# Two of six triangular inversions: 32x32 on VectorE before, 16x16 on VectorE and put together on TensorE after

## The chip, the cores and the metric

The kernel runs on one core of a Trainium2 chip. The metric is the device time of one execution in microseconds (us), from the first to the last instruction with what the launch adds around them. Below, PE is TensorE, DVE is VectorE, ACT is ScalarE, POOL is GpSimd and SP is SyncE.

## The reference

```python
def _attn_ref(q, k, v, beta):                     # B=4, H=8, S=768, D=48
    k_n = k / (np.linalg.norm(k, axis=-1, keepdims=True) + 1e-06)
    state = np.zeros((B, H, D, D))
    for t in range(S):
        kt, vt, bt = (k_n[:, :, t], v[:, :, t], beta[:, :, t, None])
        y[:, :, t] = np.einsum('bhd,bhde->bhe', q[:, :, t], state)
        v_old = np.einsum('bhde,bhd->bhe', state, kt)
        state = state + bt[:, :, :, None] * np.einsum('bhd,bhe->bhde', kt, vt - v_old)
    return y

x = _attn_ref(...)            # as (B*S, H*D) = (3072, 384)
x = g1(x @ w_in1) @ w_out1    # d_ff = 2048, g1 piecewise quadratic
x = g2(x @ w_in2) @ w_out2    # g2(h) = h * clip(h + 3, 0, 6) / 6
```

## The kernel before, in words

The recurrence over time is cut into chunks of C = 64 steps. Inside a chunk the update needs the inverse of a lower triangular 64x64 matrix, identity plus scaled key products, for each of 32 batch-heads. A group g is two chunks of all batch-heads: NU = 32 units of two 64x64 matrices each, stacked on the 128 partitions. There are NG = 6 groups, and each is worked through in GQ = 4 steps q (two slabs of four head pairs each).

The inverse of a group is built in two layers:

- **32x32 blocks, DVE.** PE computes the key products (`gram`, L335), ACT copies their diagonal 32x32 blocks to `KD` (L635) and the lower left blocks to `KO` (L641). DVE transposes `KD` so that each of the 128 blocks (32 units, four quadrants) lies along one partition (`Nb`, L832), scales it by `gam` (L841) and runs forward substitution: for each of 31 columns one multiply (L861) and one add (L865), each waiting for the one before. Then it scales (L843) and transposes the result back to the layouts that PE wants: `XH` (L846, and two more copies of it, L852 and L854) and `TH` (L850). For group 0 each multiply and add is cut in two halves that overlap (`invert_first`, L888 and L892).
- **The lower left 32x32 block of each 64x64 matrix, PE and ACT.** `first_cross_a` and `first_cross_b` (L393, L405) for group 0, `cross_a` and `cross_b` (L420, L433) for each later step, with ACT copying the results (L660 and L668, L675 and L684).

Order of work. The start phase has group 0 alone: keys, key products, norms, inverse. While DVE inverts, PE runs 90 filler matmuls on the identity (`keep_busy`, L565). Then come the four steps of group 0, whose PE work is `update_product` (L452), `output_and_state` (L473, L476), `state_product` (L363), `transpose_y` (L486 to L489) and the key products of group 2. After them the first MLP starts on tile 0, while steps 4 to 23 of the recurrence are woven into it. Its work comes in units that alternate: a hidden unit (nine matmuls of 128x512, L505 to L507, then a gate on ACT and DVE) and a projection unit (nine matmuls, L520 to L525), which waits for the gate. `LEAD` = 12 units go before step 4; `place` says at which units each later step's parts stand. On DVE the inversion of group g+1 is filled in between gates (`fill_share`, `fill_at`), by a table of costs. POOL scales values (L1119), squares keys (L1100), masks products (L1083), zeroes `Tb` (L1089) and splits the weights (L1123).

The order in which each engine runs its instructions is written out by hand: `chain_tensor`, `chain_scalar`, `chain_vector`, `chain_gpsimd`, `chain_sync`.

Of the kernel before, what the change touches and what calls it, by code (L numbers as in the profile page):

```python
# [27 lines left out]
INV = 65  # L28
SPARE = 2 * PW
LEAD = 12  # L30


def gated_delta_then_two_mlps(nc, gram_in, chain_in, k_block, beta, consts, w_mlp1, w_mlp2, out):
# [10 lines left out]
    with ExitStack() as ctx:  # L44
# [33 lines left out]
        mask = cb("mask", [128, C])  # L78
        kg = [cb(f"kg{i}", [128, 2 * NP * C]) for i in range(2)]
# [4 lines left out]
        KD = cb("KD", [128, NU, HC])  # L84
# [20 lines left out]
        prod = cb("prod", [128, 264])  # L105
        one = cb("one", [128, 2])
# [35 lines left out]
        xh_rdy, th_rdy, xt_rdy = sem("xh_rdy"), sem("th_rdy"), sem("xt_rdy")  # L142
        vn_rdy, nb_in = sem("vn_rdy"), sem("nb_in")
# [78 lines left out]

        def batches(ap, q):
# [6 lines left out]
        def chain_sync(e):  # L230
# [50 lines left out]
            e.dma_start(mask[:, :], consts[:, 128:128 + C]).then_inc(con_ld, 16)  # L281
            load_first_k(0)
# [41 lines left out]
        def chain_tensor(e):  # L324
# [59 lines left out]

            def first_cross_a():

                e.wait_ge(xh_rdy, 1)
# [9 lines left out]
            def first_cross_b():  # L397
                e.wait_ge(f_sb, GQ)
                e.wait_ge(th_rdy, 1)
# [9 lines left out]
            def cross_a(q, first):  # L409
# [3 lines left out]
                if q % GQ == 0:  # L413
                    e.wait_ge(xh_rdy, g + 1)
# [10 lines left out]
            def cross_b(q):  # L425
                e.wait_ge(f_sb, q + 1)
                if q % GQ == 0:
                    e.wait_ge(th_rdy, q // GQ + 1)
# [9 lines left out]
            def update_product(q):  # L438
# [5 lines left out]
                if q % GQ == 0:  # L444
                    e.wait_ge(xt_rdy, q // GQ + 1)
# [93 lines left out]
            e.wait_ge(con_ld, 32)  # L539
# [20 lines left out]
            e.wait_ge(gram_sb, 2 * GB)  # L560

            def keep_busy(n):

                for _ in range(n):
                    e.matmul(ybank[1][:, 0:128], ident[:, :], ident[:, :], start=True, stop=True)  # L565

            keep_busy(90)
            first_cross_a()
            keep_busy(8)
            e.wait_ge(mt_raw, GQ)  # L570
            first_cross_b()
            keep_busy(8)
            for q in range(0, GQ, 2):
# [6 lines left out]
                keep_busy(4)  # L580
# [5 lines left out]
                keep_busy(8)  # L586
            e.wait_ge(gram_sb, 3 * GB)
            units_to(LEAD - 2)
# [26 lines left out]
        def chain_scalar(e):  # L615
# [12 lines left out]
            def diagonal_out(n, src):  # L628
                e.wait_ge(gram_mm, n + 1)
                if n % GB == 0:  # L630
                    e.wait_ge(nb_in, n // GB)
                u, blocks = block_of(n, src)
                for quad in range(4):
                    a, c = HC * quad, HC * (quad % 2)
                    m = e.activation(KD[a:a + HC, u, :], blocks[a:a + HC, :, c:c + HC], ACT.Copy)  # L635
# [16 lines left out]
            def masked_raw(q, src):  # L652
                e.wait_ge(kq_mm, q + 1)
                e.activation(x1_mt[:, 2 * NP * q:2 * NP * (q + 1), :], src[:, :].rearrange("p (v c) -> p v c", c=C),
                             ACT.Copy).then_inc(mt_raw, 1)

# [100 lines left out]
            masked_raw(3, Q)  # L757
            first_cross_a()
# [13 lines left out]
            norm(2)  # L772
            units_to(LEAD - 2)
# [24 lines left out]
        def chain_vector(e):  # L798
# [12 lines left out]
            STEPS = INV + OUTS  # L811

            def inv_cost(n):

                return 5 if n == 0 or n >= INV else 3 if n in (1, INV - 1) else 1

            INV_COST = sum(inv_cost(n) for n in range(STEPS))

            def inv_step(g, n):
# [7 lines left out]
                if n == 0:  # L827
                    if g:
                        e.wait_ge(gram_sb, GB * (g + 1))
                    else:  # L830
                        e.wait_ge(kd_sb, GB)
                    e.transpose(nb, KD[:, :, :].rearrange("p u j -> p j u")).then_inc(nb_in, 1)  # L832
# [11 lines left out]
                elif n >= INV:  # L844
                    if n == INV:
                        e.transpose(xh[:, :, HC:C].rearrange("p u i -> p i u"), tij).then_inc(xh_rdy, 1)  # L846
                    elif n == INV + 1:
                        if g:
                            e.wait_ge(x12_mm, GQ * g)
# [16 lines left out]
                m.then_inc(inv_own, 1)  # L866
                inv_done[0] += 1

            def half_step(j, cut):

                mid = (j + 1 + HC) // 2
                lo, hi = ((j + 1, mid), (mid, HC))[cut]
                first = 128 if cut else 0
                return lo, hi, prod[:, first:first + (hi - lo) * (j + 1)].rearrange("p (i c) -> p i c", c=j + 1)

            def invert_first():
                for n in range(2):
                    inv_step(0, n)
                for j in range(HC - 1):
                    w = j + 1  # L880
                    cuts = (0, 1) if (j + 1 + HC) // 2 > j + 1 else (1,)
                    for kind in (0, 1):
                        for cut in cuts:
                            lo, hi, pr = half_step(j, cut)
                            whole = len(cuts) == 1 or (j == 0 and kind == 0)
                            e.wait_ge(inv_own, inv_done[0] - (0 if whole else 1))
                            if kind == 0:
                                m = e.tensor_tensor(  # L888
                                    pr, Nb[:, HC * j + lo:HC * j + hi].unsqueeze(2).to_broadcast([128, hi - lo, w]),
                                    Tb[:, HC * j:HC * j + w].unsqueeze(1).to_broadcast([128, hi - lo, w]), ALU.mult)  # L890
                            else:
                                m = e.tensor_tensor(tb[:, lo:hi, 0:w], tb[:, lo:hi, 0:w], pr, ALU.add)  # L892
                            m.then_inc(inv_own, 1)
                            inv_done[0] += 1
                for n in range(INV - 1, STEPS):
                    inv_step(0, n)
# [511 lines left out]
```

## Time and profile before

| | |
|---|---|
| median of 3 runs | 1099.21 us (1098.07 to 1100.93) |
| profiled execution | 1098.34 us, span of the core 1096.6 us |
| PE busy | 94% of the span |
| DVE, ACT, POOL busy | 62%, 43%, 11% |
| mean granted TensorE clock | 0.981 |

The profile gives for each engine the busy time, for each waiting instruction what released it ("issue" where the profile shows nothing that it waited for), and the transfers. A matmul of fp32 data stands in the records twice, as two passes, each with its weight load.

### The profile page before, as it was taken

What the parts mean: (1) busy time and instruction counts of PE and PEld (TensorE: products, weight loads), DVE (VectorE), ACT (ScalarE), POOL (GpSimd) and SP (SyncE); (2) the same over time, 40 slices, a digit from 0 to 9 for tenths busy, and PEclk for the clock granted to TensorE, in tenths of its full rate; (3) what the DMA queues carried; (4) which work ended last, traced back from release to release, by engine and by line L of the source; (5) the groups of instructions that cost most, each with busy time, mean ns of one, the idle gap of its engine ahead of it and who ended that gap; (6) DMA issues with size and microseconds to landing.
All of it is one profiled execution on the core that took longest, in us unless ns stands there. A gap on an engine that the chain in (4) does not pass through costs nothing.

```text
span 1096.6 us, 24397 instructions
## 1 busy us (share of the span) xinstructions
PE 1036.1 (94%) x10740; PEld 846.5 (77%) x10740; DVE 679.4 (62%) x1240; ACT 469.4 (43%) x892; POOL 121.3 (11%) x86
## 2 busy tenths in 40 slices
PE   6877788899999999999999999999999999999998
PEld 6866566677777877787788778888888888888886
DVE  7967869877866877677434466654544544444443
ACT  6145355355555555444444466532323233232322
POOL 1602343210000000000000034200000000000000
PEclk8988899899999999999999999999999999999999
DMA  8034555575556655555555578200000000000000
GB/s 308 1 119 172 174 171 207 161 246 169 174 162 203 182 177 163 163 166 169 160 164 164 145 251 291 63 1 1 30 0 29 1 29 1 1 29 1 29 1 29
DMA packets 43897, 129.04 MB, mean 118 GB/s; under 512 B 5264, under 2 KB 5904, under 8 KB 43792
## 3 DMA queue, kind: packets, MB, share of 16 engines
q1 hardware_dynamic: 43792, 127.48, 36.6%
q8 instruction: 85, 1.39, 0.5%
q14 instruction: 20, 0.16, 0.0%
HBM read 110.17 MB, written 17.30 MB: 116 GB/s over the span
## 4 chain that ended last, share of the span: by engine, by line
PE 84%; DVE 7%; ACT 4%; issue 2%; DMA 1%; SPq 0%; ACTq 0%; DVEq 0%
PE ybank L1249 7%; PE ybank L1244 7%; PE ybank L1245 7%; PE ybank L520 5%; PE HB L505 5%; PE HB L507 4%; PE HB L506 4%; PE ybank L521 4%; PE ybank L525 4%; PE HB L1229 3%; PE HB L1230 3%; PE HB L1231 3%; PE ybank L565 3%; PE Q L452 2%; PE Q L1229 2%
## 5 line engine op out<-in xcount | busy, mean ns | idle before, releaser
L1323 DVE SCALAR_TENSOR_TENSOR gf<-ua,ub 128x512 f32<-128x512 f32 x96 | 66.5, 692 | 196.1 <-ACT ub L1282 196.1
L520 PE MATMUL ybank<-ghi,wpair 128*128 128x512 f32 x240 | 104.7, 436 | 12.3 <-DVE ghi L986 10.3
L505 PE MATMUL HB<-xhi,wpair 128*128 128x512 f32 x240 | 98.3, 409 | 2.0 <-DVE xlo L976 2.0
L521 PE MATMUL ybank<-ghi,wpair 128*128 128x512 f32 x240 | 97.2, 405 | 0.0
L983 DVE TENSOR_TENSOR gf<-ua,HB 128x512 f32<-128x512 f32 x80 | 54.4, 679 | 68.3 <-ACT ua L721 67.7
L1328 DVE TENSOR_TENSOR glo<-gf,ghi 128x512 fp32r<-128x512 f32 x112 | 91.5, 817 | 3.9
L506 PE MATMUL HB<-xlo,wpair 128*128 128x512 f32 x240 | 93.9, 391 | 0.0
L507 PE MATMUL HB<-xhi,wpair 128*128 128x512 f32 x240 | 93.9, 391 | 0.0
L719 ACT ACTIVATE ua<-HB 128x512 f32<-128x512 f32 x80 | 47.7, 596 | 103.6 <-PE HB L507 103.3
L1281 ACT ACTIVATE ua<-HB 128x512 f32<-128x512 f32 x48 | 28.7, 598 | 141.4 <-PE HB L1231 141.4
L1244 PE MATMUL ybank<-ghi,w2hi 128*128 128x512 f32 x216 | 84.1, 389 | 0.0
L1245 PE MATMUL ybank<-ghi,w2lo 128*128 128x512 f32 x216 | 84.1, 389 | 0.0
L525 PE MATMUL ybank<-glo,wpair 128*128 128x512 f32 x240 | 69.0, 396 | 3.4 <-DVE glo L989 3.4
L520 PEld LDWEIGHTS ybank<-ghi,wpair 128*128 128x128 f32 x240 | 46.5, 194 | 28.6 <-issue 9.1
L865 DVE TENSOR_TENSOR Tb<-Tb,prod 128x31 f32<-128x31 f32 (+15 forms) x155 | 66.0, 426 | 3.5
L861 DVE TENSOR_TENSOR prod<-Nb,Tb 128x31 f32<-128x31 f32 (+15 forms) x155 | 58.8, 379 | 3.2
L1249 PE MATMUL ybank<-glo,w2hi 128*128 128x512 f32 x216 | 60.7, 389 | 0.0
L989 DVE TENSOR_TENSOR glo<-gf,ghi 128x512 fp32r<-128x512 f32 x80 | 56.6, 707 | 1.6
L525 PEld LDWEIGHTS ybank<-glo,wpair 128*128 128x128 f32 x240 | 45.7, 191 | 15.2 <-DVE glo L989 5.0
L1119 POOL TENSOR_TENSOR vn<-kc,nnat 128x384 f32<-128x384 f32 x21 | 18.0, 858 | 338.8 <-DVE Rs L960 338.8
L505 PEld LDWEIGHTS HB<-xhi,wpair 128*128 128x128 f32 x240 | 45.0, 187 | 12.7 <-issue 2.2
L1326 DVE CAST ghi<-gf 128x512 fp32r<-128x512 f32 x112 | 51.5, 460 | 3.8
(197 smaller groups left out, 2335.2 us busy)
## 6 DMA issues: line engine op xcount, KB each, us to landing
wpair<-wsplit SPq DMA_DIRECT2D x160, 384.0 KB, 3.3
kc<-chain_in SPq DMA_DIRECT2D x24, 896.0 KB, 6.4
wraw<-w_mlp SPq DMA_DIRECT2D x32, 384.0 KB, 4.7
wsplit<-wpair SPq DMA_DIRECT2D x16, 768.0 KB, 4.9
kblk<-k_block SPq DMA_DIRECT2D x6, 768.0 KB, 6.4
out_t<-x SPq DMA_DIRECT2D x6, 768.0 KB, 3.3
kg<-gram_in SPq DMA_DIRECT2D x16, 256.0 KB, 3.1
x<-gram_in SPq DMA_DIRECT2D x2, 768.0 KB, 6.2
```

The lines of the kernel that those rows point to most:

```text
L505: e.matmul(hbank[F % 2][:, :], wh[:, 0, c], xhi[x][:, k, :], start=k == 0, stop=False)
L506: e.matmul(hbank[F % 2][:, :], wh[:, 0, c], xlo[x][:, k, :], start=False, stop=False)
L507: m = e.matmul(hbank[F % 2][:, :], wl[:, 0, c], xhi[x][:, k, :], start=False, stop=k == KC - 1)
L520: e.matmul(ybank[k][:, :], wh[:, 1, c], ghi[F % 2][:, :], start=f == 0, stop=False)
L521: e.matmul(ybank[k][:, :], wl[:, 1, c], ghi[F % 2][:, :], start=False, stop=False)
L525: m = e.matmul(ybank[k][:, :], wh[:, 1, c], glo[F % 2][:, :], start=False, stop=f == NF - 1)
L865: m = e.tensor_tensor(tb[:, lo:HC, 0:w], tb[:, lo:HC, 0:w], pr, ALU.add)
L1244: e.matmul(ybank[k][:, :], wh[:, 1, c], ghi[f % 4][:, :], start=f == 0, stop=False)
L1245: e.matmul(ybank[k][:, :], wl[:, 1, c], ghi[f % 4][:, :], start=False, stop=False)
L1249: mm = e.matmul(ybank[k][:, :], wh[:, 1, c], glo[f % 4][:, :], start=False, stop=f == NF - 1)
L1323: e.scalar_tensor_tensor(gi[:, :], ua[i][:, :], 6.0, ub[i][:, :], ALU.min, ALU.mult)\
L1328: e.tensor_tensor(glo[i][:, :], gi[:, :], ghi[i][:, :].bitcast(fp32), ALU.subtract).then_inc(glo_sb, 1)
```

## The change

For groups 0 and 1 (`MERGED` = 2) DVE inverts only the two 16x16 diagonal parts of each 32x32 block (`half_step`): 15 columns, four short instructions per column, two for each part, and the parts take turns. It transposes the result once to `XH` and once to `TH`. The lower left 16x16 parts are put in by PE in three stages of 128 matmuls each (32 units, four quadrants; 32 rows by 32 columns of weights, 16 columns moved), with a copy between them:

- `merge_1` on PE, then one DVE instruction that masks and shifts the result to `Fm`
- `merge_2` on PE, then ACT copies it to `XH` (`merged_x`), which also makes the second layout of `XH` by two more copies
- `merge_t` on PE, a transpose by the identity, then ACT copies it to `TH` (`merged_t`)

```diff
+            def merge_1(g, bank):
+                e.wait_ge(x16_rdy, g + 1)
+                take(bank)
+                for u in range(NU):
+                    for a in quads:
+                        m = e.matmul(bank[a, QC * u:QC * u + QC], KD[g % 2][a, u, :], XH[g % 2][a, u, HC + QC:C],
+                                     start=True, stop=True)
+                m.then_inc(m1_mm, 1)
+            def merge_2(g, bank):
+                e.wait_ge(t16_rdy, g + 1)
+                e.wait_ge(m1_sb, g + 1)
+                for u in range(NU):
+                    for a in quads:
+                        m = e.matmul(bank[a, QC * u:QC * u + QC], TH[a, u, :], Fm[a, u, :], start=True, stop=True)
...
+            def merge_t(g, bank):
+                e.wait_ge(xm_rdy, g + 1)
...
+                        m = e.matmul(bank[a, QC * u:QC * u + QC], XH[g % 2][a, u, HC:C],
+                                     ident[a, a.start:a.start + QC], start=True, stop=True)
...
-            keep_busy(90)
+            e.wait_ge(gram_sb, GB)
+            keep_busy(8, hbank[0])
+            merge_1(0, hbank[0])
+            merge_2(0, hbank[0])
             e.wait_ge(gram_sb, 2 * GB)
+            merge_t(0, ybank[2])
             first_cross_a()
...
             e.wait_ge(gram_sb, 3 * GB)
+            for i, merge in enumerate((merge_1, merge_2, merge_t)):
+                units_to(MERGE1[i])
+                merge(1, Q)
             units_to(LEAD - 2)
```

```diff
+            def merged_x(g):
+                e.wait_ge(m2_mm, g + 1)
+                x = XH[g % 2]
+                e.activation(x[:, :, HC + QC:C], merge_bank(g)[:, :].rearrange("p (u c) -> p u c", c=QC), ACT.Copy,
+                             scale=-1.0).then_inc(xm_rdy, 1)
+                e.wait_ge(xm_rdy, g + 1)
+                for a in (0, 64):
+                    m = e.activation(x[a:a + HC, :, 0:HC], x[a:a + HC, :, HC:C], ACT.Copy)
+                m.then_inc(xtm_rdy, 1)
...
-            invert_first()
+            for n in range(steps(0)):
+                inv_step(0, n)
+            merge_1(0)
...
-                    a, b = max(GQ * g - 4.6, GQ), GQ * g - 0.9
-                    fill_share(g, min((phase - a) / (b - a), 2.0), 4)
+                    a, b = GQ * g - (5.4 if g == 2 else 4.6), GQ * g - 0.9
+                    fill_share(g, min((phase - a) / (b - a), 2.0), 18)
...
             squares(1, 0)
-            for q in range(GQ):
-                masked(q)
-            for q in range(GQ):
-                scale_v(q)
+            masked(0)
+            masked(1)
+            scale_v(1)
+            masked(2)
+            masked(3)
+            zero_tb(1)
```

With it the fill shares of group 1 rise (0.50 to 0.92 of it within the steps of group 0), `finish(1)` moves from unit 10 to unit 1, and the inversion of group 2 may begin at unit 5. `MERGE1` = (3, 5, 7) says behind how many units of tile 0 the three stages of group 1 stand. `KD` becomes two buffers. `consts` carries 17 more columns and is loaded by one more transfer.

PE's instructions between the last start product and the first `update_product`, before (`ident` is the filler; a row's count is of matmuls, two passes each):

```order
L375 MATMUL Q<-x 64x64 x16
L565 MATMUL ybank<-ident 128x128 x90
L393 MATMUL HB<-XH,KO 32x32 x64
L565 MATMUL ybank<-ident 128x128 x8
L405 MATMUL PR<-x,TH 32x32 x64
L565 MATMUL ybank<-ident 128x128 x8
```

and the same place after the change:

```order
L393 MATMUL Q<-x 64x64 x16
L618 MATMUL HB<-ident 128x128 x8
L411 MATMUL HB<-XH,KD 32x16 x128
L423 MATMUL HB<-Fm,TH 32x16 x128
L433 MATMUL ybank<-ident,XH 32x16 x128
L447 MATMUL HB<-XH,KO 32x32 x64
L618 MATMUL ybank<-ident 128x128 x8
L459 MATMUL PR<-x,TH 32x32 x64
```

82 filler matmuls are gone, and 384 small ones stand before `first_cross_a`.

DVE's instructions from the end of group 1's inversion, in units 3 to 5 of tile 0, before:

```order
L865 TENSOR_TENSOR Tb<-Tb,prod 128x31
L843 TENSOR_TENSOR Tb<-Tb,gam 128x1024
L989 TENSOR_TENSOR glo<-gf,ghi 128x512
L925 TENSOR_REDUCE ss<-ksq 128x16
L934 TENSOR_SCALAR ss<-ss 128x32
L983 TENSOR_TENSOR gf<-ua,HB 128x512
L846 STREAM_TRANSPOSE XH<-Tb 128x32x32
L986 CAST ghi<-gf 128x512
L989 TENSOR_TENSOR glo<-gf,ghi 128x512
L850 STREAM_TRANSPOSE TH<-Tb 128x32x32
```

and after the change, where group 2's inversion (L988, L997, L1016, L1020) begins among the gates from unit 5 on, and group 1's has ended before the first gate:

```order
L1114 TENSOR_TENSOR gf<-ua,HB 128x512
L988 STREAM_TRANSPOSE Nb<-KD 128x1024
L1117 CAST ghi<-gf 128x512
L1120 TENSOR_TENSOR glo<-gf,ghi 128x512
L1114 TENSOR_TENSOR gf<-ua,HB 128x512
L997 SCALAR_TENSOR_TENSOR Nb<-Nb,gam 128x1024
L1016 TENSOR_TENSOR prod<-Nb,Tb 128x31
L1117 CAST ghi<-gf 128x512
```

By step 4's `state_product` the change has 14 of group 2's 62 column instructions behind it, with the transpose and the scaling ahead of them; before, none.

## Rows read from the trace of the kernel before

**Rows 1.** Busy time by stage: us, then each engine's busy us (instructions), clock, DMA share, GB/s.

```profile
47.50:64.30 16.80, 13.10 (x331) 12.55 (x330) 14.48 (x19) 4.39 (x7) 2.51 (x3) 1.00 0.01 2
64.30:101.70 37.40, 30.09 (x728) 26.97 (x728) 26.58 (x59) 17.92 (x42) 4.38 (x3) 0.82 0.42 135
101.70:137.20 35.50, 25.27 (x92) 18.06 (x92) 28.14 (x46) 13.08 (x21) 11.86 (x7) 0.90 0.62 216
137.20:230.00 92.80, 78.29 (x1330) 61.38 (x1330) 76.57 (x130) 46.82 (x95) 27.88 (x20) 0.94 0.57 188
230.00:1096.50 866.50, 855.15 (x7743) 693.75 (x7741) 492.05 (x848) 365.24 (x672) 52.65 (x39) 1.00 0.34 104
```

**Rows 2.** Timeline, start phase: start us, us, engine, line, operation, count.

```profile
52.21 2.21 PE L393 MATMUL HB<-XH,KO 32*32 32x32 f32 x128
...
56.61 2.21 PE L405 MATMUL PR<-x,TH 32*32 32x32 f32 x128 [0.20 <-issue]
...
62.14 2.14 ACT L668 ACTIVATE XH<-PR 32x512 f32<-32x512 f32 x4
```

**Rows 3.** Timeline of DVE during group 0's inversion.

```profile
17.69 1.22 DVE L841 SCALAR_TENSOR_TENSOR Nb<-Nb,gam 128x1024 f32<-128x1024 f32 x1
...
19.46 0.32 DVE L888 TENSOR_TENSOR prod<-Nb,Tb 128x30 f32<-128x30 f32 x2
19.70 0.31 DVE L892 TENSOR_TENSOR Tb<-Tb,prod 128x30 f32<-128x30 f32 x2
...
36.20 2.56 DVE L888 TENSOR_TENSOR prod<-Nb,Tb 128x96 f32<-128x96 f32 x2
...
48.80 1.96 DVE L846 STREAM_TRANSPOSE XH<-Tb 128x1024 f32<-128x1024 f32 x1
```

**Rows 4.** Timeline of POOL in the start phase.

```profile
23.64 12.50 POOL L1100 TENSOR_TENSOR ksq<-kblk 128x768 f32<-128x768 f32 x1 [19.16 <-DMA bet<-beta_block]
36.10 5.03 POOL L1083 TENSOR_TENSOR x<-x,mask 128x512 f32<-128x512 f32 x4
...
59.19 1.47 POOL L1100 TENSOR_TENSOR ksq<-kblk 128x768 f32<-128x768 f32 x1 [14.87 <-DVE ss L925]
```

**Rows 5.** The page: busy time by engine, and the transfers of instructions (packets, MB, share).

```profile
PE 1036.1 (94%) x10740; PEld 846.5 (77%) x10740; DVE 679.4 (62%) x1240; ACT 469.4 (43%) x892; POOL 121.3 (11%) x86
...
q8 instruction: 85, 1.39, 0.5%
```

**Rows 6.** Timeline of PE, the two longest waits for "issue" in group 0's steps.

```profile
80.67 0.31 PE L363 MATMUL HB<-Sst,x 48*64 48x48 f32 x2 [4.07 <-issue]
...
93.46 0.20 PE L476 MATMUL ybank<-x,kc 64*48 64x48 f32 x1 [1.02 <-issue]
```

**Rows 7.** GB/s of all transfers in 40 slices: 90.0 to 96.0 us, then 78.0 to 82.2 us.

```profile
GB/s 0 0 0 0 0 109 0 0 0 0 0 0 0 82 55 109 259 341 423 287 164 27 0 0 0 0 0 0 0 0 0 109 0 0 0 0 0 0 0 27
GB/s 444 229 210 0 34 34 34 34 0 34 34 34 0 20 39 20 20 39 20 0 0 0 0 0 0 0 0 0 0 0 0 0 0 0 0 0 0 156 0 78
```

**Rows 8.** Timeline of PE, first MLP tile: a hidden unit's first matmul and what follows one.

```profile
101.78 0.47 PE L505 MATMUL HB<-xhi,wpair 128*128 128x512 f32 x1 [2.01 <-DVE xlo L976]
...
139.97 0.39 PE L505 MATMUL HB<-xhi,wpair 128*128 128x512 f32 x1
...
142.10 0.69 PE L433 MATMUL PR<-Fs,TH 32*32 32x32 f32 x32
```

**Rows 9.** PE's waits, 101.7 to 137.2 us: for whom, us in total, times, longest.

```profile
PE ybank L520 <- DVE ghi L986: 6.7, 3, 3.1
PE ybank L525 <- DVE glo L989: 3.4, 3, 2.0
```

**Rows 10.** PE's waits, 137.2 to 230 us.

```profile
PE Q L339 <- DVE MT L949: 4.8, 3, 2.2
PE Q L486 <- DVE Sst L969: 4.6, 2, 3.6
```

More of the change, by code:

```diff
@@ L78, in gated_delta_then_two_mlps @@
         mask = cb("mask", [128, C])
+        half = cb("half", [128, 1 + QC])
         kg = [cb(f"kg{i}", [128, 2 * NP * C]) for i in range(2)]
@@ L81, in gated_delta_then_two_mlps @@
         vn = cb("vn", [128, 2, PW])
-        KD = cb("KD", [128, NU, HC])
+        KD = [cb(f"KD{i}", [128, NU, HC]) for i in range(2)]
         KO = [cb(f"KO{i}", [128, NU, HC]) for i in range(3)]
@@ L757, in chain_scalar @@
             masked_raw(3, Q)
+            merged_x(0)
+            merged_t(0)
             first_cross_a()
@@ L810, in chain_vector, with cost @@
             OUTS = 4
[L811 to L819, printed above, removed]
+            COLS = 4 * (QC - 1)
+            def cost(g, n):
+                if g < MERGED:
+                    return 20 if n in (0, COLS + 5, COLS + 6) else 7 if n == COLS + 7 else 4 if n in (1, 2) else 2
+                return 20 if n == 0 or n >= INV else 12 if n in (1, INV - 1) else 4
@@ L823, in inv_step, with merge_1, whole_step @@
+            def merge_1(g):
+                e.wait_ge(m1_mm, g + 1)
+                if g:
+                    e.wait_ge(m2_mm, g)
+                e.scalar_tensor_tensor(Fm[:, :, :], merge_bank(g)[:, :].rearrange("p (u c) -> p u c", c=QC), half[:, 0:1],
+                                       half[:, 1:1 + QC].unsqueeze(1).to_broadcast([128, NU, QC]), ALU.mult, ALU.add)\
+                    .then_inc(m1_sb, 1)
+            def whole_step(g, n):
                 gv = gam[g % 2][:, :].unsqueeze(1).to_broadcast([128, HC, HC])
@@ L865, in inv_step @@
                         m = e.tensor_tensor(tb[:, lo:HC, 0:w], tb[:, lo:HC, 0:w], pr, ALU.add)
[L866 to L896, printed above, removed]
@@ L898, in chain_vector, with inv_step, fill_share @@
+                own_step(m)
+            def inv_step(g, n):
+                if g < MERGED:
+                    half_step(g, n)
+                else:
+                    whole_step(g, n)
             inv_at = [1, 0, 0]
-            def fill_share(g, share, most=1000):
+            def fill_share(g, share, most=10000):
                 end = inv_at[2] + most
-                while inv_at[0] == g and g < NG and inv_at[2] < min(share * INV_COST, end):
+                while inv_at[0] == g and g < NG and inv_at[2] < min(share * work(g), end):
@@ L904, in fill_share @@
                     inv_step(g, inv_at[1])
-                    inv_at[2] += inv_cost(inv_at[1])
+                    inv_at[2] += cost(g, inv_at[1])
                     inv_at[1] += 1
-                    if inv_at[1] == STEPS:
+                    if inv_at[1] == steps(g):
                         inv_at[0], inv_at[1], inv_at[2] = g + 1, 0, 0
```

167 lines of the change are left out of this document (131 added, 36 removed).

## The prediction

> **What bounds the kernel now.** I read the busy time by stage first [rows 1]. From 230 us on PE is busy 855 of 866.5 us: nothing that the change touches can shorten that part, it only starts earlier or later. So the case is decided in the first 230 us, in four stretches: the start until `XH` of group 0 is complete, at 64.28 us (the copy at 62.14, 2.14 long [rows 2]), group 0's steps until the first hidden unit at 101.78, the first ten units until `cross_a` at 137.2, and the rest of tile 0 until 230.
>
> In the start DVE's chain sets the time. Group 0's column instructions run from 18.9 to 47.5, and `first_cross_a` follows at 52.21. In the units DVE sets it again: PE waits 6.7 us for `ghi` and 3.4 for `glo` [rows 9], whose instructions stand behind group 1's inversion, and DVE is busy 28.1 of 35.5 us [rows 1]. In the rest of tile 0 PE lacks 14.5 of 92.8 us [rows 1], 9.4 of it in waits for DVE's `MT` and `Sst` [rows 10].
>
> **Term 1, the start: 0.** DVE's part gets short. The scaling is two quarters of the 1.22 us instruction [rows 3], 0.6 together, to 18.3. Then 60 column instructions of 15 to 64 elements; two of 30 elements take 0.24 us from start to start (19.46 to 19.70 [rows 3]), so 0.125 each, 7.5 in all. But POOL interferes. The squares that arrive at 23.64 took 12.5 us beside DVE, and 1.47 alone; then, once POOL had its turn, it took turns: two DVE instructions of 96 elements needed 2.56 us at 36.20, one masking of 1.26 us before each [rows 3, 4]. POOL got in when DVE's instructions had shrunk to some 92 elements, and all of the new ones are shorter. So I take it that the squares, two maskings and one scaling (1.47 + 2 x 1.26 + 0.82) get in at once and cost DVE 4.8 us; bounds are 0 and 5.3. The scaling of step 0, which moves beside the norms, costs 0.4 (0 to 0.84). With 0.6 for the last scaling and 1.96 for the transpose, PE may start `merge_1` at 18.3 + 0.4 + 7.5 + 4.8 + 0.6 + 2.0 = 33.6.
>
> What follows is PE's supply of instructions, and this decides the case. 21480 loads and matmuls in 85 packets of instructions [rows 5]: one packet holds 253, that is some 64 fp32 matmuls (128 passes). A dense run at 2.14 us per 128 passes [rows 2] empties one in 2.1 us. PE stopped twice inside a run of equal matmuls, for 4.07 and 1.02 us, waiting for nothing that the profile shows [rows 6]. A transfer of one packet stands at 90.8 us, and PE goes on at 93.46, 2.6 later; the next one is at 94.7, 1.2 after that. Likewise PE goes on at 80.67 and the next packet starts at 81.9 [rows 6, 7]. So a dense run gets a packet each 3.8 us once its stock is gone. The stall at 92.2 came some 210 passes after the run began at 87.7; so I take a stock of 225.
>
> A merge stage is 256 passes, two packets. The first costs 5.4 us from a full stock (1.9 us are waits), and those behind it find the stock low. Walking through it from 33.6: `merge_1` ends at +5.4, `Fm` is there at +6.4, `merge_2` ends at +12.9, ACT's copy at +13.7, `merge_t` ends at +20.4, `first_cross_a` at +24.1, its copy at +26.3, `first_cross_b` at +28.5, the last copy at +30.7. That is 64.3 us, against 64.28: nothing is won. PE may start 18.6 us earlier than at 52.21, but the three stages and their copies put `first_cross_a` at 54.0, and packets that come too late stretch what follows it. What makes up for it: ACT's norm of group 1 held the last copy back until 62.1 before [rows 2], 3.3 us after `first_cross_b` had ended, and now its squares come off POOL by 42.
>
> The Trainium skill (Runtime: NRT & Kernel Launch, Instruction fetch mechanics) says that the fetch is hidden, as instructions are sent slower than the memory fills, and gives TensorE room for 2048 instructions. The two stalls [rows 6] speak against it here. By it the merges would run at the 4.3 us of the rival below.
>
> **Term 2, group 0's steps: -4.** PE waited 2.01 us at 101.78 for `xlo` [rows 8], which stood behind group 1's column instructions on DVE, held up by POOL's splitting. No such instruction is left there: -2. The 4.07 us stall came when the packet was held up behind large transfers (444 GB/s at 78.0 [rows 7]). Where the packets fall is shifted by 1208 instructions (1536 more for the merges, 328 fewer for the fillers), so the stall may stay or go: 0 to -4.3; I take -2, half.
>
> **Term 3, units 0 to 9: +2.8.** A unit is 2.07 to 2.13 us of PE (139.97 to 142.10 [rows 8]), ten are 20.7. Before, the rest of the 35.5 was waits. Now the projection of unit 2 still waits 1.4 us for its gate (5.6 us from a hidden unit's start to `ghi`, against 4.2 for two units), and three stages of 5.4 us stand between the units, with 4.2 us to restock in between: 20.7 + 1.4 + 16.2 = 38.3. The waits for DVE are covered by the stages. Bounds of a stage: 2.1 (its 128 small matmuls run at half the 16.7 ns per pass of [rows 2], since four quadrants are used, not two) and 7.6 (no stock).
>
> **Term 4, the rest of tile 0: -4.5.** DVE has 2 + 1.2 + 14 x 0.3 = 7.5 us of group 2's inversion behind it at step 4. The 9.4 us of waits for `MT` and `Sst` [rows 10] come from this load; I take half of them, bounds 0 and -7.5.
>
> Sum: 0 - 4 + 2.8 - 4.5 = -5.7 on the profiled execution's 1098.34, or 1092.6. The median of the runs is 0.9 above that execution, so I predict **1093.5 us**.
>
> **Rivals.**
> *Instructions are not short.* Merges run at 4.3 us (256 passes of 16.7 ns), the copy ends at 56.8 (-7.5), the stall goes too (-6.3 in term 2), units cost 20.7 + 1.4 + 12.9 = 35.0 (-0.5), and -4.5: 1079.5, on the median 1080.5. For it: 128 passes ran in 2.14 us without a stall at 52.2 and 56.6. Against it: slow filler matmuls stood before each, time enough to restock, and the longer runs stalled. The page named above would have it so. Chance 0.12.
> *POOL waits for its turn as it did for 11 us.* Then `merge_1` starts at 28.8 and all follows 4.8 us earlier: 1088.7. For it: the 12.5 us row. Chance 0.15.
> *PE becomes the bound of all of tile 0: slower.* The stages of group 1 put 768 passes into a stretch where PE had 13.4 us to spare (35.5 - 20.7 - 1.4). With c us per stage the units change by 3c - 13.4, and the other terms bring -8.5, so the kernel gets slower from c = 7.3 on. At c = 7.6, the price without a stock, +9.4; a PE short of instructions gains nothing from a lighter DVE (term 4 is 0), the start costs 2 more, as the granted clock may fall to half while PE waits for `merge_1` and a filler matmul then takes twice as long, and term 2 gives -2: +9.4, or 1108.6. For it: the granted clock is already 0.82 in group 0's steps [rows 1]. Against it: single units between the stages take few instructions, so the stock refills. Chance 0.15.
>
> **How the numbers follow.** The forecast, with its bounds, has 0.58. The range 1081 to 1105 takes in the second rival, most of the first and the lower half of the third. A measurement of this kernel tells 0.3% (3.3 us) from no change. Faster by more: the two fast rivals and 35 of the forecast's 58, as its sum lies at -5.7 with terms 2 and 4 each good for 4 us either way: 0.62. Within: 0.20. Slower: the third rival and a tail of the forecast: 0.18.
>
> **What would show it.** Term 1: `merge_1` starts at 33 to 34, the stages last 5.4, 6.5 and 6.7 us with "issue" waits inside them, transfers of instructions come each 3.8 us, and the copy at L749 ends at 64. Term 2: the first hidden unit starts at about 98, with no wait for `xlo`. Term 3: `cross_a` starts some 38 us after it. Term 4: PE's waits for `MT` and `Sst` fall from 9.4 to about 5. From 230 us of before on, everything takes the same 866 us. I am wrong if the stages show no waits inside (first rival), or if a stage among the units takes over 7 us.

## The result, and the profile after

| | before | after |
|---|---|---|
| median | 1099.29 us (1098.07 to 1100.93, 5 runs) | 1089.81 us (1086.85 to 1091.87, 5 runs) |
| ratio | | 0.9905, 95% interval 0.9889 to 0.9922 |
| profiled execution | 1098.34 us, span 1096.6 | 1087.66 us, span 1085.8 |
| mean granted clock | 0.981 | 0.978 |

The kernel is 9.5 us faster (forecast 5.7, range 1081 to 1105). The stages, from the busy time by stage of the changed kernel (columns as in [rows 1]; the cuts are the starts of `merge_1`, of the first `update_product`, of the first hidden unit and of step 4's `cross_a`):

```profile
33.40:66.30 32.90, 22.78 (x1056) 21.46 (x1057) 11.82 (x43) 7.69 (x11) 4.70 (x6) 0.58 0.09 28
66.30:92.40 26.10, 24.21 (x727) 21.77 (x728) 16.71 (x52) 17.92 (x42) 2.07 (x2) 1.00 0.45 152
92.40:131.85 39.45, 31.42 (x861) 25.14 (x859) 19.69 (x28) 16.50 (x25) 14.13 (x10) 0.91 0.61 205
131.85:230.00 98.15, 88.37 (x1548) 69.80 (x1548) 83.37 (x139) 52.75 (x107) 27.93 (x20) 0.97 0.60 204
230.00:1085.80 855.80, 844.09 (x7531) 684.69 (x7527) 478.36 (x837) 358.58 (x661) 52.76 (x38) 1.00 0.34 103
```

The reader is to see two things. Group 0's steps, 37.4 us at a mean clock of 0.82 before [rows 1], take 26.1 us at 1.00. And the merges run in a stretch whose mean clock is 0.58, close to TensorE's lower level (1.2 of 2.4 GHz), while PE is busy two thirds of it.

**The start.** DVE's column instructions, and POOL between them (timeline, start phase):

```profile
23.97 2.71 DVE L967 TENSOR_TENSOR Tb<-Tb,prod 128x60 f32<-128x60 f32 x2
26.61 2.09 DVE L963 TENSOR_TENSOR prod<-Nb,Tb 128x55 f32<-128x55 f32 x2
```

```profile
23.88 1.50 POOL L1238 TENSOR_TENSOR ksq<-kblk 128x768 f32<-128x768 f32 x1 [7.46 <-DMA kblk<-k_block]
25.34 2.49 POOL L1221 TENSOR_TENSOR x<-x,mask 128x512 f32<-128x512 f32 x2
```

A pair of such DVE instructions lasts 0.34 us elsewhere, and 2.71 and 2.09 where POOL's fall between: 4.1 us lost, and POOL's squares got in at once (1.50 us) where they took 12.5 before [rows 4]. The Trainium skill (SBUF — State Buffer, Who interferes with whom) calls the ports that the two engines share an exclusive lock, and counts a DVE instruction with two SBUF inputs and a POOL instruction that reads SBUF among those that contend for it; the stretched pairs agree with that.

PE's merges (timeline of PE, same kernel; a pass is one weight load and one matmul in the records, and a stage is 256 passes):

```profile
33.47 2.40 PE L411 MATMUL HB<-XH,KD 32*32 32x16 f32 x206 [4.08 <-DVE XH L934]
37.59 0.88 PE L411 MATMUL HB<-XH,KD 32*32 32x16 f32 x50 [1.73 <-issue]
39.41 1.26 PE L423 MATMUL HB<-Fm,TH 32*32 32x16 f32 x78 [0.94 <-DVE Fm L974]
41.63 1.91 PE L423 MATMUL HB<-Fm,TH 32*32 32x16 f32 x128 [0.96 <-issue]
45.35 0.93 PE L423 MATMUL HB<-Fm,TH 32*32 32x16 f32 x50 [1.82 <-issue]
47.06 1.25 PE L433 MATMUL ybank<-ident,XH 32*32 32x16 f32 x77 [0.78 <-ACT XH L725]
48.99 1.90 PE L433 MATMUL ybank<-ident,XH 32*32 32x16 f32 x128 [0.68 <-issue]
52.71 0.78 PE L433 MATMUL ybank<-ident,XH 32*32 32x16 f32 x44 [1.83 <-issue]
...
58.13 3.76 PE L618 MATMUL ybank<-ident 128*128 128x128 f32 x16
```

PE stops behind 206 passes, and then after each 128 (50 and 78, 128, 50 and 77, 128): 128 passes are 256 instructions, one packet. A run of 128 passes needs 1.9 us and starts 3.7 us after the one before it (41.63 to 45.35, 48.99 to 52.71). The DMA view of 32 to 62 us has nothing but these packets, one each five slices of 0.75 us (the first two are six apart):

```profile
GB/s 0 0 0 22 0 0 0 0 0 22 0 0 0 0 22 0 0 0 0 22 0 0 0 0 22 0 0 0 0 22 0 0 0 0 22 0 0 0 0 0
...
q8 instruction: 7, 0.11, 1.8%
```

**Group 0's steps.** PE's waits from 66.4 to 92.5 us, all of them; the stalls of 4.07 and 1.02 us [rows 6] and the wait for `xlo` [rows 8] are gone:

```profile
PE ybank L357 <- ACT KO L705: 1.3, 2, 0.8
PE PR L381 <- issue: 0.5, 1, 0.5
PE Q L506 <- issue: 0.3, 1, 0.3
```

**Units 0 to 9.** The stages of group 1 (timeline of PE):

```profile
100.20 1.64 PE L411 MATMUL Q<-XH,KD 32*32 32x16 f32 x175
103.91 0.86 PE L411 MATMUL Q<-XH,KD 32*32 32x16 f32 x81 [2.06 <-issue]
...
110.38 1.48 PE L423 MATMUL Q<-Fm,TH 32*32 32x16 f32 x157 [0.87 <-DVE Fm L974]
114.84 1.57 PE L423 MATMUL Q<-Fm,TH 32*32 32x16 f32 x99 [2.98 <-issue]
...
122.26 1.34 PE L433 MATMUL Q<-ident,XH 32*32 32x16 f32 x138
124.41 1.17 PE L433 MATMUL Q<-ident,XH 32*32 32x16 f32 x118 [0.81 <-issue]
```

**The rest of tile 0.** PE's waits, 131.8 to 230 us:

```profile
PE Q L540 <- DVE Sst L1100: 2.3, 1, 2.3
...
PE Q L357 <- DVE MT L1080: 0.2, 1, 0.2
```

9.4 us of waits for `MT` and `Sst` [rows 10] have become 2.5.

By term, in us. Each kernel was profiled twice, the second time beside the last experiments (`before_again`, 1099.45 us, and `after_again`, 1094.15 us):

| stretch | before, two profiles | after, two profiles | difference of the means | forecast |
|---|---|---|---|---|
| 1: until the first `update_product` | 64.4, 64.3 | 66.3, 65.1 | +1.4 | 0 |
| 2: group 0's steps | 37.4, 36.9 | 26.1, 30.0 | -9.1 | -4 |
| 3: units 0 to 9 | 35.4, 38.2 | 39.4, 41.7 | +3.8 | +2.8 |
| 4: from step 4's `cross_a` to the end | 959.4, 958.3 | 954.0, 955.6 | -4.0 | -4.5 |
| span | 1096.6, 1097.7 | 1085.8, 1092.3 | -8.0 | -5.7 |

So the open question is term 2: why group 0's steps gained twice the forecast, and how much of the first profile's 11.3 us there is that one execution's.

### The profile page after: what moved, and what is told of

Its sections match the earlier page's. It is cut to its first block, busy times and chain, and to the rows that moved or that the text cites. A ratio compares the mean times of both kernels' runs of the same rounds, so it can differ in the third digit from the quotient of the medians.

```text
span 1085.8 us, 27093 instructions
## 1 busy us (share of the span) xinstructions
PE 1030.5 (95%) x12112; PEld 842.1 (78%) x12112; DVE 637.1 (59%) x1178; ACT 475.4 (44%) x900; POOL 110.4 (10%) x86
## 4 chain that ended last, share of the span: by engine, by line
PE 86%; DVE 5%; ACT 4%; issue 2%; DMA 2%; SPq 0%; POOL 0%; ACTq 0%; DVEq 0%
PE ybank L1386 7%; PE ybank L1391 7%; PE ybank L1387 7%; PE ybank L574 5%; PE HB L559 5%; PE HB L560 4%; PE HB L561 4%; PE ybank L575 4%; PE ybank L579 4%; PE HB L1372 4%; PE HB L1373 4%; PE HB L1371 4%; PE Q L506 2%; DMA wraw<-w_mlp 2%; PE PR L1373 2%
## 5 line engine op out<-in xcount | busy, mean ns | idle before, releaser
L574 PE MATMUL ybank<-ghi,wpair 128*128 128x512 f32 x240 | 101.5, 423 | 10.2 <-DVE ghi L1117 7.4
L559 PE MATMUL HB<-xhi,wpair 128*128 128x512 f32 x240 | 100.0, 417 | 0.0
L561 PE MATMUL HB<-xhi,wpair 128*128 128x512 f32 x240 | 94.8, 395 | 0.0
L575 PE MATMUL ybank<-ghi,wpair 128*128 128x512 f32 x240 | 94.7, 394 | 0.0
L1470 DVE TENSOR_TENSOR glo<-gf,ghi 128x512 fp32r<-128x512 f32 x112 | 85.2, 761 | 3.9
L1120 DVE TENSOR_TENSOR glo<-gf,ghi 128x512 fp32r<-128x512 f32 x80 | 58.8, 735 | 1.9
L1016 DVE TENSOR_TENSOR prod<-Nb,Tb 128x31 f32<-128x31 f32 (+15 forms) x124 | 53.4, 430 | 2.7
L559 PEld LDWEIGHTS HB<-xhi,wpair 128*128 128x128 f32 x240 | 45.8, 191 | 10.7
L561 PEld LDWEIGHTS HB<-xhi,wpair 128*128 128x128 f32 x240 | 45.7, 191 | 10.3
L560 PEld LDWEIGHTS HB<-xlo,wpair 128*128 128x128 f32 x240 | 46.0, 192 | 8.4
```

Of the source, the lines that this page charges most:

```text
L559: e.matmul(hbank[F % 2][:, :], wh[:, 0, c], xhi[x][:, k, :], start=k == 0, stop=False)
L560: e.matmul(hbank[F % 2][:, :], wh[:, 0, c], xlo[x][:, k, :], start=False, stop=False)
L561: m = e.matmul(hbank[F % 2][:, :], wl[:, 0, c], xhi[x][:, k, :], start=False, stop=k == KC - 1)
L574: e.matmul(ybank[k][:, :], wh[:, 1, c], ghi[F % 2][:, :], start=f == 0, stop=False)
L575: e.matmul(ybank[k][:, :], wl[:, 1, c], ghi[F % 2][:, :], start=False, stop=False)
L1470: e.tensor_tensor(glo[i][:, :], gi[:, :], ghi[i][:, :].bitcast(fp32), ALU.subtract).then_inc(glo_sb, 1)
```

## The experiments

My theory: the length of the merge stages is set by the supply of instructions (a packet of 256 each 3.7 to 3.8 us once the stock is gone, which lasted 206 passes in `merge_1`), POOL costs the start 4 us, and term 2 is the sum of three things: the places of packets (at which instruction of the program each packet of 256 begins), the granted clock and DVE's load. The rivals: PE is slow in the stages by itself (small weights, low clock); the granted clock alone, or the lighter DVE alone, explains term 2.

**One stage more (`e1_merge_t_twice`).**

```diff
-                for u in range(NU):
+                for u in list(range(NU)) * (1 if g else 2):
```

> The changed kernel with group 0's third stage (L433) run twice, 256 passes more of the same matmuls. Theory (PE is short of instructions): two packets more at 3.8 us, so first_cross_a starts 7.6 us later than in the changed kernel (53.3 us there). Rival (the array or the issue of matmuls sets the rate): 256 passes at the 14.8 ns of one undisturbed block (128 passes in 1.90 us), 3.8 us later.

Measured: 1099.82 us (1 run; before 1100.82). `first_cross_a` starts at 60.42, not 53.29, with `merge_1` 0.8 us later: 6.4 us more for 256 passes. PE's timeline in the doubled stage:

```profile
49.21 1.90 PE L433 MATMUL ybank<-ident,XH 32*32 32x16 f32 x128 [0.41 <-issue]
52.66 1.90 PE L433 MATMUL ybank<-ident,XH 32*32 32x16 f32 x128 [1.55 <-issue]
56.12 1.90 PE L433 MATMUL ybank<-ident,XH 32*32 32x16 f32 x128 [1.55 <-issue]
```

Each 128 passes take 1.90 us and then PE waits; a run each 3.45 us here and each 3.7 us in the change, a little faster than the 3.8 that the forecast took. At PE's own rate the 256 passes would have added 3.8 us. The 6.4 us lie nearer the theory's 7.6.

**Half as many instructions in a stage (`e10_stages_in_one_pass`).**

```diff
+            def top(ap):
+                return ap.bitcast(mybir.dt.bfloat16)[:, 1::2]
...
-                        m = e.matmul(bank[a, QC * u:QC * u + QC], KD[g % 2][a, u, :], XH[g % 2][a, u, HC + QC:C],
+                        m = e.matmul(bank[a, QC * u:QC * u + QC], top(KD[g % 2][a, u, :]), top(XH[g % 2][a, u, HC + QC:C]),
```

(and likewise in `merge_2` and `merge_t`). This halves the instructions, and it also cuts the numbers that the stages put in to 8 bits of mantissa.

> The change with the operands of all merge stages read as the upper 16 bits of their fp32 numbers (bfloat16, stride 2), so a matmul is one pass and a stage 128 loads and matmuls pairs, one packet and not two; the numbers put into the lower left 16x16 parts are cut to 8 bits of mantissa. Theory (a stage's 5.4 to 6.7 us are set by the supply of a packet per 3.8 us): the stages of group 0 find their instructions mostly there and last 2.0 to 3.0 us, first_cross_a starts at 42.5 to 44.5 and not at 53.3, the last XH copy ends at 54 to 56, 10 to 12 us earlier; in the units a stage costs 2 to 3 us in place of 5.4, another 6 to 9 us less. The whole is at 1070 to 1075, ratio 0.973 to 0.978. Rival (a stage is slow because PE loads 32x32 weights in four quadrants at half clock): a pass keeps its 20 to 26 ns, a stage lasts 2.7 to 3.3 us without a wait for issue inside it, and the gain is the same or smaller by 3 us: the waits inside the stages tell the two apart.

Measured: 1070.87 us (1065.87 to 1073.40, 4 runs), ratio 0.9743, interval 0.9721 to 0.9766. Timeline of PE:

```profile
33.44 1.20 PE L414 MATMUL HB<-XH,KD 32*32 32x16 bf16 x128 [3.86 <-DVE XH L937]
35.95 0.77 PE L426 MATMUL HB<-Fm,TH 32*32 32x16 bf16 x78 [1.31 <-DVE Fm L977]
37.35 0.55 PE L426 MATMUL HB<-Fm,TH 32*32 32x16 bf16 x50 [0.63 <-issue]
38.73 0.77 PE L436 MATMUL ybank<-ident,XH 32*32 32x16 bf16 x77 [0.83 <-ACT XH L728]
40.97 0.55 PE L436 MATMUL ybank<-ident,XH 32*32 32x16 bf16 x51 [1.48 <-issue]
```

The first stage has no wait inside and lasts 1.2 us; the others stop once each, at the edge of a packet. `first_cross_a` starts at 41.45 (the theory had 42.5 to 44.5), the last copy ends at 54.3, and units 0 to 9 take 32.6 us, not 39.4. PE's own rate accounts for the smaller part. A stage of 256 fp32 passes that has all its instructions lasts 3.61 us (`merge_1` in `e9`, below), so three stages at 1.2 us could save 7.2 us; `first_cross_a` gained 11.8. The rest was, in the main, waiting for instructions: PE's waits for "issue" inside the stages add up to 7.0 us in the change and to 2.1 here. The whole kernel's gain is not all supply: the units ran at full clock throughout in this profile, where the change had 6.8 us at half, and of the 6.8 us that they gained some 2.7 are the clock's (an estimate at 0.4 us per us at half clock, worked out under the second profiles).

**POOL later (`e3_pool_late`).**

```diff
             scale_v(0)
+            zero_tb(1)
             squares(1, 0)
...
-            zero_tb(1)
```

`zero_tb(1)` waits for DVE's transpose to `TH`, so POOL stands still while DVE inverts.

> The changed kernel, with POOL's squares, maskings and scalings put behind its zeroing of Tb, so that they come after DVE's inversion of group 0. Theory (POOL's four instructions stood in the way of DVE's): merge_1 starts 4.5 us earlier than 33.5, and as nothing else in the start depends on POOL, the copy at L749 ends some 4.5 us earlier than 66.2: 0.4% faster than the changed kernel, ratio to before 0.986. Rival (DVE was slowed by something else, or POOL's work is now late for the steps): ratio 0.990 or more.

Measured: 1085.02 us (1081.65 to 1089.86, 6 runs), ratio 0.9873, interval 0.9847 to 0.9899. POOL's next instruction behind the first scaling:

```profile
31.03 0.95 POOL L1227 MEMSET Tb<- 128x1024 f32 x1 [14.80 <-DVE TH L939]
```

`merge_1` starts at 29.41, 4.06 us earlier: that is the price of the contention in the change, against 4.8 in the forecast. The start's gain is read from the trace; that of the whole, 3.5 us against the change by the ratios, is hardly clear of noise, as the two intervals just overlap. The last copy ends at 61.4, 4.8 earlier. The same timeline tells clock and supply apart, as `merge_1` now begins at full clock:

```profile
29.41 1.91 PE L411 MATMUL HB<-XH,KD 32*32 32x16 f32 x206
33.75 0.87 PE L411 MATMUL HB<-XH,KD 32*32 32x16 f32 x50 [2.43 <-issue]
```

Its first 206 passes are 0.5 us shorter than in the change, and the wait behind them is 0.7 us longer: the stage is no faster for the clock.

**No third stage (`e4_transpose_on_dve`).** DVE transposes `XH` to `TH` for groups 0 and 1.

```diff
-            merge_t(0, ybank[2])
...
+            def merge_t(g):
+                e.wait_ge(xm_rdy, g + 1)
+                e.transpose(TH[:, :, :].rearrange("p u j -> p (u j)"), XH[g % 2][:, :, HC:C]).then_inc(tm_rdy, 1)
```

> The changed kernel without the third stage on PE for both groups: one DVE transpose of XH (some 2 us) makes TH instead, with no ACT copy. 512 passes less on PE. Theory (PE is short of instructions): first_cross_a starts at 47 us and not at 53.3, and the units get some 3.5 us shorter (a stage of 3.3 us there, DVE has room), together 7 to 9 us: ratio to before 0.983. Rival (PE's stages are not what the start waits for, or DVE is): ratio 0.989 or more.

Measured: 1081.40 us (1074.75 to 1088.22, 6 runs), ratio 0.9832, interval 0.9799 to 0.9864. `first_cross_a` starts at 46.68, 6.6 us earlier, for a stage of 6.4 us in the change.

**Both (`e7_pool_late_dve_t`).** The two edits above together.

> The change with both edits that were faster alone: POOL clears Tb before the squares of group 1, and DVE transposes XH to TH for groups 0 and 1 in place of the third stage on PE. Theory (the start is a chain of POOL's contention, DVE and PE's supply of instructions, and a dropped stage gives back supply as well as time): merge_1 at 29.3, first_cross_a at 42.5, the last copy ends at 55 to 56, and both savings add: 1100.8 - 15.8 (the first edit) - 19.4 (the second) + 9.5 (the change alone, counted twice) = 1075, ratio to before 0.976 to 0.978. Rival (something else holds the first hidden unit at 92, as all three kernels had it at 91.8 to 92.4 in their profiles): the second edit adds nothing beyond 92, and the ratio stays at 0.982 or above.

Measured: 1073.73 us (1070.14 to 1078.18, 6 runs), ratio 0.9766, interval 0.9741 to 0.9790. `first_cross_a` at 42.42, the last copy ends at 54.7, the first hidden unit starts at 83.4: nothing holds that unit at 92. Alone the edits brought 3.5 and 8.0 us against the change (by the ratios), together 15.3; the runs of this one also have a mean clock of 0.981 (median), those of the two 0.976, so a part of what they bring together beyond the sum may be the clock's. It is the fastest version that keeps fp32.

**More fillers in the kernel before (`e2_before_kept_busy`).**

```diff
             first_cross_b()
-            keep_busy(8)
+            keep_busy(20)
```

> The kernel before, with 20 filler matmuls in place of 8 behind first_cross_b, so that PE works until 63.7 us and not until 60.8. Theory (a good part of the 11.3 us that group 0's steps became shorter is the granted clock, at half from 64.1 to 71.0 and 81.2 to 88.0 us before, at full in the changed kernel): the clock stays at full behind 64, and the first hidden unit starts 3 to 7 us earlier than 101.75; faster by 0.3 to 0.6%. Rival (it is the lighter DVE and the packets): under 1 us, same time within 0.1%.

Measured: 1100.30 us (10 runs), ratio 0.9999, interval 0.9984 to 1.0014. This expectation fell. The clock did stay full for longer, until 78.9 and not 64.1 (71.1 in `before_again`), but PE then ran out of instructions sooner. Its waits in group 0's steps in this run:

```profile
PE HB L363 <- issue: 2.5, 1, 2.5
PE HB L505 <- DVE xlo L976: 2.3, 1, 2.3
PE PR L473 <- issue: 2.0, 1, 2.0
PE ybank L339 <- issue: 1.3, 1, 1.3
...
```

The steps took 36.0 us, 6.8 of them at half clock (before: 37.4 and 13.4), with stalls of 6.4 us (before: 5.1 [rows 6]). The stall at L363 is there in both profiles of before (4.1 and, in `before_again`, 2.8 us) and here with 2.5, so it belongs to the program; the one at L473 shows in the two profiles in which PE arrives there at full clock (here and `before_again`) and not in the third.

**Packets half a packet earlier, in the kernel before (`e8_before_half_a_packet`).**

```diff
-            keep_busy(90)
+            keep_busy(58)
+            for _ in range(64):
+                e.matmul(ybank[1][:, 0:64], ident[:, :], ident[:, 0:64], start=True, stop=True)
```

> The kernel before with 32 of the 90 start fillers of 128 columns replaced by 64 of 64 columns: the same columns, 128 loads and matmuls more, so all packets of instructions fall half a packet earlier in the program from there on. Theory (the stall of 4.1 us at 80.7 comes from the place of a packet beside the large loads of kc and kg): its place and size change, to under 2 us or to a place elsewhere by more than 3 us, and the first hidden unit moves by 1 to 4 us either way; the whole kernel moves by as much, 0.996 to 1.003. Rival (the stall belongs to the work at that place, wherever the packets fall): 4 us again at 80 to 81, and the whole within 0.1% of before.

Measured: 1102.60 us (1099.70 to 1107.01, 7 runs), ratio 1.0035, interval 1.0014 to 1.0057. The stalls for instructions inside group 0's steps fell from 5.1 and 6.0 us to 1.9 (1.6 of them at L363), and the steps took 32.2 us, not 37. Not all of this is the packets': only 3.4 us of these steps ran at half clock, against 13.4 and 10.2 in the two profiles of before, which is worth about as much (8.4 us less, 3.4 at 0.4 each), and PE waited 4.1 us for `xlo`, not some 2. But the edit was not free: a filler pass at full clock costs 112 ns at 64 columns as at 128 (the 128 passes of 64 columns took 14.4 us; of the row below, the first 3.4 us ran at half clock), so `first_cross_a` started 7.6 us later, which I had not expected, and the steps 4.3 us later, and that ate the gain.

```profile
30.77 14.84 PE L565 MATMUL ybank<-ident 128*128 128x128 f32 x116 [3.51 <-ACT KO L643]
```

**The same in the changed kernel (`e9_after_half_a_packet`).**

```diff
             keep_busy(8, hbank[0])
+            for _ in range(32):
+                e.matmul(hbank[0][:, 0:16], ident[:, :], ident[:, 0:16], start=True, stop=True)
```

> The change with 32 matmuls on the identity of 16 columns added in front of merge_1, 128 loads and matmuls: all packets fall half a packet earlier in the program. PE is idle there, so merge_1 still starts at 33.5. Theory (where packets fall in group 0's steps decides whether a stall for instructions shows there): the profile of the change had only 0.8 us of such waits between 66 and 92; here a stall of 1.5 to 4 us appears at another place, and the whole is 0 to 4 us slower than the change, ratio 0.990 to 0.995. Rival (the granted clock alone decides, by run): no stall over 1 us, and a stretch at half clock inside 66 to 92 costs 0.5 us per us of it, in this profile or not; the ratio stays 0.9905 within its interval.

Measured: 1100.17 us (1098.39 to 1104.94, 10 runs), ratio 1.0008, interval 0.9995 to 1.0022: all of the gain is gone, more than either expectation. Three things add up. The new fillers were not hidden, and `merge_1` starts at 38.07 and not 33.47:

```profile
29.18 8.96 PE L623 MATMUL HB<-ident 128*128 128x16 f32 x64
38.07 3.61 PE L411 MATMUL HB<-XH,KD 32*32 32x16 f32 x256
```

`merge_1` itself, with a fuller stock behind slow fillers, runs its 256 passes without a wait in 3.61 us, all of it at half clock. Second, in group 0's steps the stalls are back, 5.2 us:

```profile
PE HB L381 <- issue: 2.8, 1, 2.8
PE ybank L357 <- issue: 1.2, 1, 1.2
...
```

Third, the clock: 10.2 of these 33.6 us and 13.7 of the 44.1 us of the units ran at half clock. One run with all three in it doesn't tell how much of the 10 us each is worth; that the stalls come back with the places of the packets is what it shows.

**Group 0 alone merged (`e5_group0_only`).**

```diff
-    MERGED = 2
+    MERGED = 1
...
-            for i, merge in enumerate((merge_1, merge_2, merge_t)):
-                units_to(MERGE1[i])
-                merge(1, Q)
...
-                at0 = (0.50, 0.80)[q // 2]
+                at0 = (0.20, 0.45)[q // 2]
```

> The change with group 0 alone merged (MERGED = 1): group 1 is inverted whole by DVE, with the fill shares, the place of finish(1) and the start of group 2's inversion of the kernel before; no merge stage stands among the units. Theory (the gain is a sum over places, and group 0's steps gained mainly because no half-clock stretch and no stall for instructions fell into them, not because DVE is lighter): merge_1 at 33.5 and the last XH copy at 66.2 as in the change; the first hidden unit at about 94.5 (the wait for xlo comes back, 2 us); cross_a 35.5 us behind it, as before, not 39.5; the waits for MT and Sst back to 9 us, so the rest of tile 0 takes the 5.5 us back. Sum against the change +2 - 4 + 5.5 = +3.5: about 1093, ratio to before 0.994. Rival (group 1's lighter inversion on DVE is what brought the gain in group 0's steps as well): the first hidden unit at 101 to 103 again and the whole at 1099 to 1101, ratio 1.000. Rival 2 (the stages of group 1 cost more than their lighter DVE load brings): the kernel is faster than the change, 1084 to 1087.

Measured: 1096.92 us (1094.69 to 1103.81, 12 runs), ratio 0.9980, interval 0.9963 to 0.9996. It lies between the theory (1093) and the first rival (1099 to 1101). PE's waits from 67.6 to 99.9 us:

```profile
PE HB L559 <- DVE xlo L1100: 2.3, 1, 2.3
PE ybank L506 <- DVE xlo L1100: 1.6, 1, 1.6
PE ybank L357 <- ACT KO L702: 1.2, 2, 0.6
PE PR L381 <- issue: 0.3, 1, 0.3
```

The stalls for instructions stay away (0.3 us), so group 0's part of the change alone moved the packets to better places; the waits for DVE's `xlo` return, 3.9 us and not 2. The steps take 32.2 us (4.9 of them at half clock), the rest from `cross_a` 960.8, about as before. So of the 9.5 us about 2 are group 0's, and some 7 come only with group 1's lighter inversion and with group 2's earlier start, which this edit takes back as well; what the earlier start is worth is the next run's question.

**Group 2 begins as before (`e6_group2_as_before`).**

```diff
-                    a, b = GQ * g - (5.4 if g == 2 else 4.6), GQ * g - 0.9
+                    a, b = max(GQ * g - 4.6, GQ), GQ * g - 0.9
```

> The change with one line put back: the inversion of group 2 begins at step 4, as before, not at unit 5. Theory of term 4: PE's waits for MT and Sst in the rest of tile 0 were 9.4 us before and 2.5 in the change because 14 columns of group 2 are done ahead; put back, cross_a of step 4 starts where the change has it (131.9, or up to 1 us earlier, with less on DVE), and the waits return: the rest takes 4 to 5.5 us more, the kernel 1093.5 to 1095, ratio to before 0.995. Rival (the rest of tile 0 got faster for another reason, such as granted clock or the places of packets): no more than 1.5 us slower than the change, ratio 0.990 to 0.992.

Measured: 1097.55 us (1090.46 to 1103.54, 12 runs), ratio 0.9979, interval 0.9960 to 0.9999. That is further from the change than the 0.995 expected, and `cross_a` starts at 138.6, not 131.9. But from there to the end it took 959.1 us, 3.5 and 5.1 more than the two profiles of the change, and PE's waits for `MT` and `Sst` are back, 8.2 us (138.6 to 230 us):

```profile
PE Q L540 <- DVE Sst L1100: 5.1, 2, 3.5
PE Q L357 <- DVE MT L1080: 3.1, 2, 2.1
```

The second profile of the change had as much half clock in this stretch (15.2 us, here 15.5; the first had 6.9), so the 3.5 us are not the clock's: term 4 is that line. The other 3 to 4 us of the distance to the change go with the clock (median 0.971 over the runs, against 0.975); why its runs have less of it I did not settle.

The same run serves term 2, as its instructions are those of the change until unit 5. Busy time by stage of group 0's steps, in `after_again` and in this run:

```profile
65.00:95.00 30.00, 26.94 (x727) 23.96 (x728) 17.83 (x55) 17.95 (x42) 1.91 (x2) 0.89 0.41 133
```

```profile
65.46:96.77 31.31, 28.30 (x727) 25.16 (x728) 16.90 (x48) 17.96 (x42) 1.92 (x2) 0.84 0.39 123
```

**Second profiles (`after_again`, `before_again`).** No edit.

> The changed kernel once more, for a second profile. In its first profile the granted clock was full from 61.7 to 112.9 us. A run of e6, whose instructions are the same until unit 5, had it at half from 75.3 to 85.6 and took 31.3 us, not 26.1, for group 0's steps. Theory (the 11 us that the first profile showed in group 0's steps against before are partly the luck of one profile): the steps take 26 to 32 us here, and each us at half clock in them costs 0.5 us. Rival (they are a property of the changed program): 26.1 us again within 0.5 and no half clock between 66 and 92.

> The kernel before once more, for a second profile. In the first one group 0's steps took 37.4 us, 13.7 us of it at half clock, with stalls for instructions of 4.1 and 1.0 us and one for xlo of 2.0. Theory (the stall belongs to the places of packets, which are the same in each run of one program; the half clock does not): a stall of 3 to 4 us near 80 again, and 0.5 us less for each us at half clock less. Rival (both are luck): no stall over 2 us.

Measured: 30.0 and 36.9 us for group 0's steps. Both kernels are seen to vary, the changed one more: one and the same stream of instructions took 26.1, 30.0 and (in `e6`) 31.3 us. The clock's share can be read off. In `after_again` 6.8 of the 30.0 us ran at half clock, and PE's busy time is 26.94; with none it is 24.21, with 10.2 us it is 28.30. That is 0.4 us of PE time for each us at half clock, and the kernel before lies near the same line (13.4 us at half, 30.09 busy, 0.44 each). In `before_again` the stall at L363 was 2.8 us (I had expected 3 to 4), beside one of 2.5 at L473 that the first profile did not have.

## Why the prediction was right or wrong

**Term 1, 0: off by 1.4.** `merge_1` started at 33.5 (33.6 foreseen), the stages lasted 5.0, 6.9 and 6.4 us (5.4, 6.5, 6.7), `first_cross_a` started at 53.3 (54.0). Supply of instructions sets these times: shown by `e1` and `e10`. What the prediction weighed from the Trainium skill (Runtime: NRT & Kernel Launch, Instruction fetch mechanics: the fetch is mostly hidden, and TensorE has room for 2048 instructions) does not hold for this stretch, where PE stopped after 206 passes, 412 instructions; its block of 256 instructions does, as PE then stops after each 128 passes. The miss lies behind the stages: `first_cross_a` took 4.9 us with a wait of 1.0 for instructions inside (3.7 foreseen), and the 16 filler passes at 58.13 took 3.76 us at half clock, where 2.05 is the time at full clock.

**Term 2, -4: the step that failed.** It measured -9.1 over two profiles each, -11.3 in the first pair. Over before's two profiles and the three of the changed stream, the steps went from 37.1 to 29.1 us. The parts: the wait for `xlo`, -2.2 (foreseen -2). Stalls for instructions went from 5.1 and 6.0 to 0.5, 1.9 and 1.6, or -4.2; the forecast had named this as the bound and taken half of it. Moving the packets does both, it brought stalls down in `e8` and back in `e9`, so the size could not be read from before. And 6.1 us fewer at half clock (11.8 to 5.7), 2.4 at 0.4 each, for which the sum had no term at all, though [rows 1] showed 0.82; with 13.4 and 10.2 us in the two profiles of before and 0, 6.8 and 10.2 in the three of the change it is not shown that the change brings this, and it may be the luck of these profiles. Waits for ACT's `KO` give back 1.1. Together -7.7 of the -8.0. Against the rival that the clock alone did it speaks `e2`, where 6.8 us at half clock went with steps of 36.0 us; against the lighter DVE alone, `e5`, where PE waited longer for DVE than before and the steps still took 32.2.

**Term 3, +2.8: +3.8 measured.** The stages took 4.6, 6.9 (with 0.9 of waiting for `Fm`) and 3.3 us, 14.8 in all against 16.2. With 20.7 for the units and 1.2 for `ghi` that makes 36.7 of the first profile's 39.4; the other 2.7 fit 0.4 us for each of 6.8 us at half clock, for which this term had no price either.

**Term 4, -4.5: -4.0 measured,** and `e6` puts it on the one line that lets group 2 begin early. The waits went lower than foreseen, 9.4 to 2.5 us, and others took part of it: PE waits 3.1 us for ACT's `KO` in that stretch, 1.3 before. (In the bound of this term 2 + 1.2 + 14 x 0.3 is 7.4, not 7.5.)

**The sum.** Terms 1, 3 and 4 cost 2.9 us more than forecast together, and term 2 brought 5.1 more. That the whole came out near the forecast is in part luck: the misses have opposite signs.

**The rivals.** "Instructions are not short" is refuted by the waits inside the stages. "POOL waits its turn" did not happen, but `e3` shows what it would have brought: 4.06 us at `merge_1`, near the 4.8 of the forecast. "PE becomes the bound, slower" had its point at 7.3 us per stage among the units, and they took 4.9 on average. That 32 tiny matmuls more can cost the whole gain, by new stalls, by their own time and with a lower clock, `e9` showed, and the prediction had no such rival.

## What to carry to other kernels

Work moved to TensorE in many tiny matmuls is paid in instructions, not in columns: count 256 per packet, and a packet per 3.45 to 3.7 us once the stock is out. Reading the operands in a one-pass type halves that bill where the lost bits of the mantissa can be spared, and a transpose left on DVE removes that stage's part of it. On such stretches an edit that adds or removes instructions shifts every later packet, so it can bring or take a stall of some us, tens of us away from where it was made: before believing a gain of that size, move the packets once without changing the work. And profile twice: in the same steps one execution of the changed program had no half clock and another had 6.8 us of it.

## What the runs showed of the hardware

- A filler matmul of fp32 with 128x128 weights costs 110 to 112 ns per pass at full clock whatever its columns: 112 with 128 columns (before, 33.6 to 52.0 us), 111 with 64 (`e8`, 14.4 us for 128 passes), 110 with 16 (`e9`, 29.2 to 34.2 us). At half clock it costs 213 (`e8` and `e9`) to 227 ns (before, 30.6 to 33.3 us).
- A pass with 32x32 weights and 16 columns costs 9.4 ns at full clock (175 in 1.64 us) and 14.8 at half (128 in 1.90).
- Between runs of one kernel the time follows the mean granted clock: `e6` 1090.46 us at 0.977 and 1103.54 at 0.966, the change 1086.85 at 0.977 and 1091.87 at 0.972, so 1.0 to 1.2 us per 0.001. What makes it come at one place in one execution and not in the next stays open.
